# Feed-forward groups 1 to 4 as two pairs: seven block products in place of eight

### What is the reference?

```python
def _moe_ref(x, w_a, w_b, w_out):      # x 3072x512, w_a and w_b 512x1536, w_out 1536x512
    a = x @ w_a
    b = x @ w_b
    return (a * b @ w_out)
```

### What does the change do?

Groups 1 and 2 are computed together, and so are groups 3 and 4. Write A for the weights of a block f, with rows a and b and columns the two halves of the contraction, and B for x, with rows those halves and columns the two groups. The four outputs C11 (a, first group), C12 (a, second), C21 (b, first) and C22 (b, second) come from seven block products (Winograd's form), of sums of blocks: S1 = A21 + A22, S2 = S1 - A11, S3 = A11 - A21, S4 = A12 - S2, T1 = B12 - B11, T2 = B22 - T1, T3 = B22 - B12, and T4 with the opposite sign of Winograd's, so that it is subtracted from B21. Each product has 6 matmuls (two pieces of the contraction, three terms). Partial sums stand in bank 0, and ScalarE copies it out at three points ("snaps"); VectorE adds them to the other banks. The sums of x and their parts are made once for a pair, those of the weights for every step by GpSimd and ScalarE, from weights read again from DRAM. The first group's down product runs one step behind, whole, after the fifth product; the second group's runs at the end of the pair ("down2"), out of a kept g. Before the last group x's and the first weights' places are filled again, so the a and b weights are loaded and split once more. Gate logits of groups 1 and 3 are now made on TensorE; those of 0, 2 and 4 remain dot products on VectorE.

```diff
@@ order of the groups @@
-        group(0, 0, True, False)
-        with eng.Fori(0, (GROUPS - 2) // 2) as i:
-            group(2 * i + 1, 1, False, False)
-            group(2 * i + 2, 0, False, False)
-        group(GROUPS - 1, 1, False, True)
+        group(0, 0, 0, True)
+        for p in range(len(PASSES)):          # PASSES = ((1, 2), (3, 4))
+            in_pass(eng, p)
+        group(GROUPS - 1, 1, 1, False)
@@ SyncE @@
+    def load_ws(sp, n):
+        f = n % KF
+        for o in range(2):
+            for e in range(2):
+                sp.dma_start(ws_raw[e * D:(e + 1) * D, :, o], ...).then_inc(ws_in, 16)
+    def sp_pass(sp, p):
+        for f in range(KF):
+            n = p * KF + f
+            if n + 2 < STEPS_DONE:
+                sp.wait_ge(ws_free, n + 2)
+                load_ws(sp, n + 2)
...
+        sp.wait_ge(product_done, PRODUCTS * KF * (p + 1))
+        if p + 1 < len(PASSES):
+            load_xs(sp, p + 1, 0)
+            load_xs(sp, p + 1, 1)
+        else:
+            for q in range(HALVES):
+                load_wab(sp, q)
+        store_y(sp, first)
+        store_scale(sp, first - 1)
+        if p + 1 == len(PASSES):
+            sp.wait_ge(down2_done, p * TURNS + 8)
+            load_x(sp, GROUPS - 1, 1)
...
+    # in group 0: load_xs(0, h) after a_done 2h + 2; load_ws(0) after a_done 8, load_ws(1) after ws_free 1
@@ GpSimd @@
+    def ws_rest(pool, n):
+        to, high, low = ws_sum[n % 2], ws_hi[n % 2], ws_lo[n % 2]
+        pool.wait_ge(ws_in, 64 * (n + 1))
+        ws_set_free(pool, n)
...             # S1, S3, S2, S4, each 128x256
+        pool.wait_ge(ws_hi_done, 3 * n + 2)
+        nc.gpsimd.tensor_tensor(low[:, A11:A12 + 1], ws_raw[:, 0:2], high[...], ALU.subtract).then_inc(ws_lo_done, 1)
+        nc.gpsimd.tensor_tensor(low[:, A22], a22, high[:, A22]..., ALU.subtract).then_inc(ws_lo_done, 1)
+        pool.wait_ge(ws_lo_done, 3 * n + 2)
+        pool.sem_inc(ws_free, 1)
+        pool.wait_ge(ws_hi_done, 3 * n + 3)
+        nc.gpsimd.tensor_tensor(low[:, S1:S4 + 1], to[:, S1:S4 + 1], high[...], ALU.subtract).then_inc(ws_lo_done, 1)
+    def pool_ff(pool):
+        ws_rest(pool, 0)
+        for p in range(len(PASSES)):
+            for f in range(KF):
+                if p * KF + f + 1 < STEPS_DONE:
+                    ws_rest(pool, p * KF + f + 1)
+            for f in range(KF):
+                pool.wait_ge(g2_hi_done, p * KF + f + 1)
+                nc.gpsimd.tensor_tensor(g2_lo[:, f], g2_raw[:, f], g2_hi(f)..., ALU.subtract).then_inc(g2_lo_done, 1)
@@ ScalarE, act_pass @@
+        for f in range(KF):
+            n = p * KF + f
+            if more: ws_high(act, n + 1, 0)      # waits for the weights; A11, A12
+            snap(n, p1_sb, AFTER_P1, c11_done)
+            if more: ws_high(act, n + 1, 1)      # A22
+            if f > 0: g1_high(n - 1)
+            snap(n, u2_sb, AFTER_U2, c21_done)
+            if more: ws_high(act, n + 1, 2)      # S1 to S4
+            snap(n, u4_sb, AFTER_U4, c22_done)
+            if n == 0: keep_y(act, 0, down_done, KF + 2)
...
+        g2_high((10,))
+        if p + 1 == len(PASSES):
+            act.wait_ge(down2_done, p * TURNS + 4)
+            split_x_hi(act, 1, 1)
+        g2_high((11,))
@@ VectorE, dve_pass @@
+        for f in range(KF):
+            if f > 0: g1_low(n - 1)
+            v.tensor_tensor(c11_sb, bank[1], p1_sb, ALU.add).then_inc(c11_done, 1)
+            dots(dve, g, d0, cuts[0])
+            v.tensor_tensor(g2_raw[:, f], bank[2], u4_sb, ALU.add).then_inc(c22_done, 1)
+            dots(dve, g, cuts[0], cuts[1])
+            v.tensor_tensor(g2_raw[:, f], bank[0], g2_raw[:, f], ALU.mult).then_inc(g2_done, 1)
+            dots(dve, g, cuts[1], cuts[2])
+            v.tensor_tensor(g_sb[:, n % 2], bank[2], u2_sb, ALU.add).then_inc(c21_done, 1)
+            v.tensor_tensor(g_sb[:, n % 2], c11_sb, g_sb[:, n % 2], ALU.mult).then_inc(g1_done, 1)
+            dots(dve, g, cuts[2], d1)
...
@@ TensorE, pe_pass @@
+        pe.wait_ge(xs_lo_done, PRODUCTS * (p + 1))
+        for f in range(KF):
+            n = p * KF + f
+            pe.wait_ge(ws_lo_done, 3 * (n + 1))
...
+            product(n, bank[0], A11, B11, True)
+            if n > 0: pe.wait_ge(c11_done, n)
+            product(n, bank[1], A12, B21, True)
+            pe.wait_ge(snap_read, SNAPS * n + SNAP_P1)
+            product(n, bank[0], S2, T2, False)
+            if n > 0: pe.wait_ge(c21_done, n)
+            product(n, bank[2], S3, T3, True)
+            pe.wait_ge(snap_read, SNAPS * n + SNAP_U2)
+            product(n, bank[0], S1, T1, False)
+            if f > 0: down1(n - 1, range(TG))
+            pe.wait_ge(snap_read, SNAPS * n + SNAP_U4)
+            product(n, bank[0], S4, B22, False)
+            pe.wait_ge(c22_done, n + 1)
+            product(n, bank[2], A22, T4, False)
+            if f == DOT_RANK - 1: pe_rank(pe, first - 1)
+        down2(0)
+        down1(last_n, range(TG))
+        down2(1)
+        down2(2)
+        pe_yT(pe, first)
+        down2(3)
+        down2(4)
+        pe_partial(pe, first, yT_pass)
+        down2(5)
+        pe_logits(pe, first, part_pass)
+        for f in range(6, 9): down2(f)
+        pe_rank(pe, first)
+        for f in range(9, KF): down2(f)
```

More of the change, by code:

```diff
@@ L424, in sp_weights @@
         load_wab(sp, 1)
-        sp.wait_ge(x_lo_done, READY * KD)
+        store_x(sp, 1)
+        sp.wait_ge(x_lo_done, KD)
+        stored(1)
         load_wo(sp, 1)
@@ L759, in group @@
                 store_gates_T(sp)
[L760 to L763, removed]
+                load_gate_rows(sp, 0, range(GATE_SLOTS))
+                for h in range(2):
+                    sp.wait_ge(a_done, 2 * h + 2)
+                    load_xs(sp, 0, h)
+                for n in range(2):
+                    if n == 0:
+                        sp.wait_ge(a_done, 8)
+                    else:
+                        sp.wait_ge(ws_free, n)
+                    load_ws(sp, n)
@@ L779, in group @@
-            if not first:
-                store_scale(sp, g - 1)
[L781 to L787, removed]
+                    load_gate_rows(sp, g - 1, range(3 * half + 12, min(3 * half + 15, 2 * NE)))
+                store_scale(sp, g - 1)
+                store_y(sp, g)
@@ L795, in split_x_lo, with xs_high @@
                                     ALU.subtract).then_inc(x_lo_done, 1)
+    XS_ORDER = (B11, B21, B22, T1, T2, T3, T4)
+    MIXED_FOR = {B11: 0, B21: 0, B22: 0, T1: 1, T2: 2, T4: 3, T3: 4}
+    def xs_high(act, p, which):
+        for v in which:
+            act.wait_ge(xs_in[0 if v in (B11, B21) else 1], 16 * TG * (p + 1))
+            if MIXED_FOR[v]:
+                act.wait_ge(xs_mixed, 4 * p + MIXED_FOR[v])
+            nc.scalar.copy(xs_hi[:, v], xs_raw[:, v]).then_inc(xs_hi_done, 1)
@@ new lines, in ws_set_free, with ws_high @@
+    def ws_set_free(eng, n):
+        if n < 2:
+            eng.wait_ge(a_done, (10, KF)[n])
+        else:
+            eng.wait_ge(product_done, PRODUCTS * (n - 1))
+    def ws_high(act, n, part):
+        to = ws_hi[n % 2]
+        if part == 0:
+            act.wait_ge(ws_in, 64 * (n + 1))
+            ws_set_free(act, n)
+            ins = nc.scalar.copy(to[:, A11:A12 + 1], ws_raw[:, 0:2])
+        elif part == 1:
+            ins = nc.scalar.copy(to[:, A22], ws_raw[:, 3])
+        else:
+            act.wait_ge(ws_mixed, 4 * (n + 1))
+            ins = nc.scalar.copy(to[:, S1:S4 + 1], ws_sum[n % 2][:, S1:S4 + 1])
+        ins.then_inc(ws_hi_done, 1)
@@ new lines, in pool_ff, with act_pass, snap, g1_high @@
+    def pool_ff(pool):
[6 more added lines that the diff above has]
+                pool.wait_ge(g2_hi_done, p * KF + f + 1)
+                nc.gpsimd.tensor_tensor(g2_lo[:, f], g2_raw[:, f], g2_hi(f).bitcast(F32), ALU.subtract).then_inc(g2_lo_done, 1)
+    def act_pass(act, p):
+        first, second = PASSES[p]
+        def snap(n, to, after, used):
+            act.wait_ge(product_done, PRODUCTS * n + after)
+            if n > 0:
+                act.wait_ge(used, n)
+            nc.scalar.copy(to, bank[0]).then_inc(snap_read, 1)
+        def g1_high(n):
+            act.wait_ge(g1_done, n + 1)
+            if n > 1:
+                act.wait_ge(down1_done, n - 1)
+            nc.scalar.copy(g_hi[:, n % 2], g_sb[:, n % 2]).then_inc(g1_hi_done, 1)
+        def g2_high(fs):
+            for f in fs:
+                act.wait_ge(g2_done, p * KF + f + 1)
+                if f >= 2:
+                    act.wait_ge(g1_done, KF * (p + 1))
+                if f >= 2 + RING:
+                    act.wait_ge(down2_done, p * TURNS + f - RING + 1)
+                nc.scalar.copy(g2_hi(f), g2_raw[:, f]).then_inc(g2_hi_done, 1)
+        for f in range(KF):
+            n = p * KF + f
+            more = n + 1 < STEPS_DONE
+            if more:
+                ws_high(act, n + 1, 0)
+            snap(n, p1_sb, AFTER_P1, c11_done)
+            if more:
+                ws_high(act, n + 1, 1)
+            if f > 0:
```

(94 more changed lines are left out.)

333 lines of the change are left out of this document (269 added, 64 removed).

### Where does the old version spend its time?

One profiled execution on the slowest core, in us unless ns is written; L12 is line 12 of the kernel. 1 busy time (PEld: TensorE's weight loads), 2 busy tenths in 40 slices (PEclk: granted clock), 3 DMA queues, 4 the chain that ended last, 5 costly groups with the idle time before them and its releaser, 6 DMA issues.

```text
span 1019.2 us, 17541 instructions
## 1 busy us (share of the span) xinstructions
PE 1009.2 (99%) x5742; PEld 835.5 (82%) x5743; DVE 596.2 (58%) x1339; ACT 283.9 (28%) x491; POOL 119.5 (12%) x108
## 2 busy tenths in 40 slices
PE   8999999999999999999999999999999999999998
PEld 6898888888888888888888888887888888888886
DVE  4455432667577747774777688676644535454642
ACT  3544332221221122112211212132434333333431
POOL 5781000000000000000000000001211221111211
PEclk9999999999999999999999999999999999999999
DMA  9999600511151133104210433012753425254311
GB/s 361 377 328 327 162 1 0 119 48 42 59 107 42 42 79 88 52 32 110 66 52 22 119 130 124 22 42 73 269 192 122 163 92 170 76 186 146 120 36 38
DMA packets 56042, 118.13 MB, mean 116 GB/s; under 512 B 8997, under 2 KB 23781, under 8 KB 55472
## 3 DMA queue, kind: packets, MB, share of 16 engines
q1 hardware_dynamic: 51200, 103.40, 32.3%
q0 software_dynamic: 4480, 13.91, 4.1%
q10 hardware_dynamic: 304, 0.09, 0.0%
HBM read 100.57 MB, written 17.61 MB: 116 GB/s over the span
## 4 chain that ended last, share of the span: by engine, by line
PE 96%; DMA 2%; DVE 1%; POOL 0%; SPq 0%; issue 0%; ACT 0%; DVEq 0%; POOLq 0%
PE bank L1074 38%; PE bank L1102 19%; PE bank L1440 15%; PE bank L1464 15%; PE bank L1448 2%; DMA rows<-in_steps 2%; PE bank L594 1%; PE bank L564 1%; PE bank L673 1%; PE bank L608 1%; DVE probs L522 1%; PE bank L576 1%; POOL q_dec L460 0%; SPq L384 0%; PE bank L1139 0%
## 5 line engine op out<-in xcount | busy, mean ns | idle before, releaser
L1006 DVE SCALAR_TENSOR_TENSOR products<-y_sb,gate_row 128x512 f32<-128x512 f32 x320 | 221.0, 691 | 13.0 <-ACT y_sb L824 2.9
L1074 PE MATMUL bank<-x_hi,wab_hi 128*128 128x512 f32 x576 | 224.2, 389 | 0.2 <-issue 0.2
L1074 PE MATMUL bank<-x_hi,wab_lo 128*128 128x512 f32 x576 | 224.1, 389 | 0.0
L1074 PE MATMUL bank<-x_lo,wab_hi 128*128 128x512 f32 x576 | 224.1, 389 | 0.0
L1440 PE MATMUL bank<-w,xe 128*128 (+1 forms) x648 | 158.9, 399 | 0.2 <-issue 0.2
L1440 PEld LDWEIGHTS bank<-w,xe 128*128 128x128 f32 x648 | 119.3, 188 | 27.9 <-issue 1.5
L1020 DVE TENSOR_TENSOR g_sb<-bank,b_sb 128x512 f32<-128x512 f32 x72 | 49.7, 691 | 139.0 <-PE bank L1074 139.0
L1074 PEld LDWEIGHTS bank<-x_hi,wab_hi 128*128 128x128 f32 x576 | 108.1, 188 | 22.8 <-issue 0.4
L1074 PEld LDWEIGHTS bank<-x_hi,wab_lo 128*128 128x128 f32 x576 | 108.1, 188 | 22.5
L1074 PEld LDWEIGHTS bank<-x_lo,wab_hi 128*128 128x128 f32 x576 | 108.1, 188 | 22.4
L1102 PE MATMUL bank<-wo_hi,g_hi 128*128 128x512 f32 x288 | 112.9, 392 | 0.0
(11 more groups left out here) (179 smaller groups left out, 1063.5 us busy)
## 6 DMA issues: line engine op xcount, KB each, us to landing
raw<-in_w SPq DMA_DIRECT2D x64, 512.0 KB, 5.9
gate_row<-xT_dram SPq DMA_DIRECT2D x80, 256.0 KB, 3.2
rows<-in_steps SPq DMA_DIRECT2D x20, 768.0 KB, 7.6
rows<-in_steps SPq DMA_DIRECT2D x24, 256.0 KB, 8.4
wab_raw<-in_weights SPq DMA_DIRECT2D x24, 256.0 KB, 9.4
x_rows<-y_sb SPq DMA_DIRECT2D x6, 1024.0 KB, 8.6
xT_dram<-x_all SPq DMA_DIRECT2D x4, 1024.0 KB, 14.1
x_raw<-xT_dram SPq DMA_DIRECT2D x16, 256.0 KB, 8.2
```

What stands on the lines that cost most here:

```text
L1006: nc.vector.scalar_tensor_tensor(products, y_sb[:, t], 1.0, gate_row[e % GATE_SLOTS], ALU.mult, ALU.mult, accum_out=L3[:, t, e:e + 1]).the ...
L1074: ins = nc.tensor.matmul(to, wab(w, f, j), x[s][:, k, :], start=(k == 0 and m == 0), stop=(k == KD - 1 and m == 2))
```

### How long did it take before?

| what | value |
|---|---|
| measured, median of 3 | 1022.12 us (1021.53 to 1023.52) |
| profiled execution, span | 1019.2 us |
| TensorE busy | 1009.2 us, 99% |
| TensorE weight loads busy | 835.5 us, 82% |
| VectorE busy | 596.2 us, 58% |
| ScalarE busy | 283.9 us, 28% |
| GpSimd busy | 119.5 us, 12% |
| share of TensorE in the chain that ended last | 96% |
| mean DMA rate | 116 GB/s |

### Did it help?

New time over old: 1.0164, so slower.

The changed kernel takes 1039.47 us (median; 1038.02 to 1039.93) against 1022.13 us: slower by 1.64%, ratio 1.0164 with a 95% interval of 1.015 to 1.0179. The forecast was 1012 us, faster.

What follows compares the result with a forecast made beforehand. TensorE, busy 99% of the span, was taken to bound the kernel. 1022.1 us less 32.3 of matmuls, plus 8 of logits and some 15 at the seams, gave about 1013; predicted 1012 us, between 1001 and 1025.

Steps and rivals of the forecast that it cites:

- Removed work: Up matmuls on TensorE: 144 go over 24 steps at 0.224 us each, taking 32.3 us off the path.
- Logits on TensorE, 8 us: Gate logits of groups 1 and 3 by transposes and matmuls: 4.0 us each, 8 us added in all.
- Inside a pair I expect little waiting: Steps of 54 matmuls last 12.1 us; ScalarE needs about 5 us of it, GpSimd an estimated 7.8 us.
- The entry into the first pair: Low parts about 2 us late, second weight set about 1 to 2 us, dots ahead of third bank's read about 3 us.
- The way out: Last group's x, asked for after the eighth down block, is split before the last high part; TensorE waits about 5 us.
- the waits for the last sum: In both down tails TensorE waits about 1 us for the last sum.
- the entry to the second pair: Seam between the two pairs: entering the second costs some 1.5 us.
- Late transfers of the weight sets at every step: Rival: 1 us at each of 24 steps, 10 us at way out, about 1040 us; slower by over 0.2%: 0.16.

### Why was the prediction wrong?

The forecast was 1012 us; the changed kernel took 1039.5 us where the one before took 1022.1 us. The largest single cause: the new work on GpSimd (370 us busy for 120) stretches VectorE's dot products, and TensorE sits out what stands behind them, about 11 us in the steps of the pairs, none of it foreseen. The rest is at the seams: the entry cost 10 us where some 6 were foreseen, the way out 8 where 5 were, and the last group 7 where nothing was. With 8 us of logits, which were foreseen, and the smaller waits, 50 us came onto TensorE's path where 32.6 us had been taken away.

1. Removed work: right. 144 up matmuls went. The spacing of matmuls in an undisturbed stretch is 0.2267 us and not 0.224, so they gave 32.6 us, not 32.3.

2. Logits on TensorE, 8 us: right. The two sets cost 7.7 us, and 1.7 us of waits for VectorE's copies beside them.

3. "Inside a pair I expect little waiting" was the step that failed first, and the sum had no term for it. GpSimd was priced at an estimated 7.8 us a step (9.4 measured), and VectorE's dots were taken at the length they had with GpSimd idle. In the pairs a dot lasts 1215 ns in the mean and up to 2.8 us, because an operation of VectorE with two inputs in SBUF ends only after the GpSimd operation that was running when it started: all 126 that met one ended 0.54 to 0.64 us after it. Behind the stretched dot stands the bank read for which the seventh product waits, so the ten steps between first and last take 129.8 and 128.2 us for 122.4: 13.2 us, of which 1.6 belong to the entry (item 4). Shown three ways: with GpSimd's low parts left out eight of these ten steps took 12.24 us, the length without waits, all twenty together 11.5 us less, and the kernel 1026.9 us, 12.6 us less; with the same work in pieces of 128x256 the mean dot fell to 907 ns, though the kernel gained only 2.8 us, since the raw weights were then freed later and ScalarE waited for the next ones; and in the version with mended seams, pieces together with ScalarE's first bank copy ahead of its weight splits brought 1019.9 to 1010.7 us. The Trainium skill, in "SBUF — State Buffer", section "SBUF: two separate sides", states that a VectorE operation with two SBUF inputs and a GpSimd operation that reads SBUF exclude each other for a whole instruction; by that rule a dot's delay is the rest of the GpSimd operation. The trace agrees: a dot that started with 2.14 us of a GpSimd operation left took 2.69 us, and an operation with an input in PSUM took 679 ns beside a busy GpSimd. The rule would have put this term into the sum.

4. The entry into the first pair was said to cost some 6 us and cost 10: 3.6 us of gap, 4.8 us in the first step, 1.6 in the second. The waits themselves were of the size foreseen (3.2, 0.7 and 1.8 us). What was left out is what follows them: for about 4 us after the gap the granted clock was 0.58 and matmuls started every 0.43 us. With the high parts made a block earlier and no dot ahead of the first bank reads the clock stayed at 1.00 there, and the kernel took 1033.8 us, 5.7 us less.

5. The way out, where ScalarE splits the last group's x before it makes the last block's high part, was said to cost 5 us: the wait was 5.8 us, and again about 2 us lost at a clock of 0.50 came behind it. With the last high part ahead of the split of x the wait was gone; the kernel took 1036.1 us and, repeated, 1034.2, between 1029.2 and 1037.2. Why the slower of these executions are slower isn't known.

6. The last group wasn't in the sum and lost 7 us. It got six splits of reloaded weights (7.4 us of VectorE) on top of 64 dot products in an order that was already full. With them moved into the tail before it, where VectorE stood idle for 6 us, it took 101.2 us as before, and the kernel 1032.2 us.

7. The seams that were priced rightly: the waits for the last sum (2 x 1.0 us) and the entry to the second pair (1.3 us for 1.5). Late transfers of the weight sets at every step, named as the strongest way to a slower kernel and put at about 1040 us, were not the cause, near as that number is to 1039.5: two of 24 came late.

What each repair brought is not additive to the last microsecond (alone they gave 2.8, 3.4 to 5.2, 7.2 and 5.7 us), but together they account for the loss: with GpSimd's work in pieces, ScalarE's first bank copy ahead of the weight splits, the entry, the way out and the weight splits mended and the last sum awaited at its bank, the same seven products take 1010.7 us, 1.0% less than the kernel before (0.988 to 0.9913). That this is near the forecast of 1012 us is luck in part: the version holds six repairs, some of them of seams that the forecast had priced in.

### What carries over to other kernels?

When work moves to GpSimd, look up which VectorE operations beside it have both inputs in SBUF, and price each at its own length plus what is left of the longest GpSimd operation; short pieces cut that, at the price of a later end of GpSimd's own work. On an engine that is 99% busy, fewer matmuls pay only as far as every queue behind it keeps its order: ask at each seam what stands ahead of the operation that TensorE waits for, and add to a wait of two or three microseconds the slow matmuls behind it. Moving one operation away from a late reader can make another reader later (one dot moved, 13 us lost), so follow it to its new neighbours.

### What did the runs show of the hardware?

- VectorE's dot of two 128x512 SBUF inputs took 0.68 to 0.69 us beside an idle GpSimd, mostly 1.0 to 1.2 us when it met pieces of 128x256, and up to 2.8 us when it met one operation of 128x1024; operations of the same size with an input in PSUM took 0.68 to 0.69 us in all cases. It works the other way too: GpSimd's 128x256 took 0.74 us alone and 1.0 to 1.2 us when VectorE's operation held it up.
- The granted clock fell to between 0.50 and 0.58 behind single gaps of 5.8, 3.2 and 2.4 us, and also behind two waits of 0.7 and 1.8 us in one step: here is the stretch after those two, kernel after, in the same columns as the windows above.

```profile
196.00:199.70 3.70, 3.70 (x11) 2.90 (x10) 1.38 (x2) 1.30 (x3) 2.97 (x4) 0.54 0.66 100
```

- A wait of TensorE cost more than its length: the second matmul behind such a wait started 0.12 us late, and a 0.38 us wait lengthened the stretch by 0.66 us (first two spacings 0.77 and 0.34 us for 0.2267 each).
